# Mixture layers in units of two tiles: first matmul from split parts with 256 rows moving

## The diff under test

Where an expert has two tiles left they are taken together as one unit. Its hidden layer is three float32r products (w1_hi x x_hi, w1_hi x x_lo, w1_lo x x_hi) with 256 rows moving; for that the parts of w1 are made once for an expert, and those of x once for a unit. An odd tile of an expert comes first, alone, in plain float32, and so do the first two tiles of a phase. The output stays as it was, one tile after the other. Rows are loaded, transposed, routed and scattered for two tiles in each unit, an odd one's second tile being padding. The weight slots are two instead of four, and a slot is refilled as soon as its raw weights have been used for the last time; the ring of rows is replaced with one buffer of two tiles.

```diff
-    RING = 4
-    WSLOT = 4
+    WSLOT = 2
+    UNIT = 2 * P
...
+        w1_hi, w1_lo = sb("w1_hi", [P, DC, F]), sb("w1_lo", [P, DC, F])
+        xT_hi, xT_lo = sb("xT_hi", [P, 2, DC, P]), sb("xT_lo", [P, 2, DC, P])
+        hT_hi, hT_lo = sb("hT_hi", [P, FC * UNIT]), sb("hT_lo", [P, FC * UNIT])
...
+        PAIR_BANK, ONE_BANK = 1, 3
+        xTp = ps[:, 0:2, :]
...
+                p, slot, behind = ph[phase], e % WSLOT, e + WSLOT
+                free = sp.value_load(tab(phase, T_FREE, e), min_val=FIRSTS, max_val=NT)
+                if behind < E:
+                    tiles = sp.value_load(tab(phase, T_N, behind), min_val=0, max_val=NT)
+                reload(slot, LOADS * phase + e // WSLOT + 1)
+                sp.wait_ge(p.w2_split, free * 4)
+                sp.sem_inc(carried, 1)
+                sp.wait_ge(p.h_ready, free * 4)
+                sp.sem_inc(carried, 1)
+                sp.wait_ge(p.w1_split, 4 * (e + 1))
+                if behind < E:
                     sp.sem_inc(carried, 1)
                     with sp.If(tiles > 0):
-                        load_w(sp, phase, e + WSLOT, slot, 2 * phase + 2)
+                        load_w(sp, phase, behind, slot)
                     with sp.Else():
                         sp.sem_inc(w1_loaded[slot], 16)
                         sp.sem_inc(w2_loaded[slot], 16)
                 else:
-                    load_w(sp, 1, slot, slot, 3)
+                    load_w(sp, 1, behind - E, slot)
...
+                def load_rows(t):
+                    for i, row in enumerate((T_ROW, T_ROWB)):
+                        at = pool.value_load(tabs[phase][0:1, row, ds(t, 1)], min_val=0, max_val=TAIL)
+                        pool.dma_start(xb[:, i, :], queues[phase][ds(at, P), :]).then_inc(p.loaded, 16)
...
+                        pool.wait_ge(p.loaded, t * 32 - 32)
                         carry()
-                        load_rows(row_of(t + RING), ds(t % RING, 1))
+                        take_rows(t, slice(0, 2), xb[:, :, kept])
+                        pool.wait_ge(p.x_transposed, t + 1)
+                        carry()
+                        load_rows(t + 1)
...
+                def split_w1(slot, e):
+                    for n in range(4):
+                        dve.wait_ge(p.w1_hi_ready, e * 4 + (n + 1))
+                        vec.tensor_tensor(w1_lo[:, n, :].bitcast(f32r), w1s[slot][:, n, :], w1_hi[:, n, :], ALU.subtract).then_inc(p.w1_split, 1)
...
+                def split_x(t):
+                    dve.wait_ge(p.x_copied, t + 1)
+                    vec.tensor_tensor(xT_lo[:, :, :, :].rearrange("p i c t -> p (i c t)").bitcast(f32r),
+                                      xTp.rearrange("p i n -> p (i n)"), xT_hi[:, :, :, :].rearrange("p i c t -> p (i c t)"),
+                                      ALU.subtract).then_inc(p.x_split, 1)
...
+                def begin_unit(t, slot):
+                    first_unit = dve.value_load(tabs[phase][0:1, T_FIRST, ds(t, 1)], min_val=0, max_val=1)
+                    finish_behind(t)
                     dve.sem_inc(carried, 1)
-                    return (dve.value_load(tabs[phase][0:1, T_SLOT, ds(t + 1, 1)], min_val=0, max_val=WSLOT - 1),
-                            dve.value_load(tabs[phase][0:1, T_FIRST, ds(t + 1, 1)], min_val=0, max_val=1))
-                def split_next(t, slot, first_tile):
-                    with dve.If(first_tile > 0):
-                        split_w2(ds(slot, 1), t * 4 + 4)
+                    with dve.If(first_unit > 0):
+                        split_w2(slot, t * 4)
                     with dve.Else():
                         dve.sem_inc(p.w2_split, 4)
...
+                def two_tiles(t):
+                    if phase == 0:
+                        find_begun(count2[:, 0:1])
+                    split_h(t, 0, 2)
+                    split_h(t, 1, 2)
+                    if phase == 0:
+                        route_begin(t)
+                    split_h(t, 2, 2)
+                    if phase == 0:
+                        route_end(t)
+                    split_h(t, 3, 2)
...
+                with dve.Fori(0, LOADS) as eo:
+                    for slot in range(WSLOT):
+                        begin, tiles = packed_of(dve, phase, eo, slot)
+                        with dve.If(tiles > 1):
+                            split_w1(slot, eo * WSLOT + slot)
+                        with dve.Else():
+                            dve.sem_inc(p.w1_split, 4)
+                        with dve.If((tiles & 1) > 0):
+                            t = dve.snap(begin).with_bounds(min_val=FIRSTS, max_val=NT - 1)
+                            chain_from(t)
+                            dve.sem_inc(p.x_split, 1)
+                            begin_unit(t, slot)
+                            one_tile(t)
+                            assert chain[2] == chained, chain[2]
+                        with dve.If(tiles > 1):
+                            with dve.Fori(0, tiles >> 1) as te:
+                                t = dve.snap(te + (begin + (tiles & 1))).with_bounds(min_val=FIRSTS, max_val=NT - 1)
+                                chain_from(t)
+                                split_x(t)
+                                begin_unit(t, slot)
+                                two_tiles(t)
...
+                def round_x(t):
+                    act.wait_ge(p.x_transposed, t + 1)
+                    sc.activation(xT_hi[:, :, :, :].rearrange("p i c t -> p (i c t)").bitcast(f32r),
+                                  xTp.rearrange("p i n -> p (i n)"), ACT.Copy).then_inc(p.x_copied, 1)
...
+                def begin_unit(t, slot, eo):
+                    first_unit = act.value_load(tabs[phase][0:1, T_FIRST, ds(t, 1)], min_val=0, max_val=1)
+                    act.wait_ge(p.tile_done, t * 2 + 2)
+                    with act.If(first_unit > 0):
+                        act.wait_ge(w2_loaded[slot], weights_loaded(phase, eo))
+                        act.sem_inc(carried, 1)
+                        split_w2(slot)
+                    with act.Else():
+                        act.sem_inc(p.w2_hi_ready, 4)
...
+                with act.Fori(0, LOADS) as eo:
+                    for slot in range(WSLOT):
+                        begin, tiles = packed_of(act, phase, eo, slot)
+                        with act.If(tiles > 1):
+                            split_w1(slot, eo)
...
+                def transpose_x(t, ahead_of=None):
+                    if ahead_of is None:
+                        pe.wait_ge(p.first_loaded[t], 16)
+                        srcs = [firsts[phase][t]]
                     else:
-                        pe.wait_ge(p.xq_copied, value)
-                    for c in range(DC):
-                        last = tr(xTp[:, c, :], src[:, c * P:(c + 1) * P], ident[:, :])
+                        pe.wait_ge(p.loaded, ahead_of * 32)
+                        srcs = [xb[:, i, :] for i in range(2)]
+                    for i, src in enumerate(srcs):
+                        for c in range(DC):
+                            last = tr(xTp[:, i, c * P:(c + 1) * P], src[:, c * P:(c + 1) * P], ident[:, :])
                     last.then_inc(p.x_transposed, 1)
-                def transpose_y(value, p=p):
+                def transpose_y(value, tiles, p=p):
...
+                    for i in range(2):
+                        for c in range(DC):
+                            last = tr(yTp[tiles][:, i, c * P:(c + 1) * P], y2[:, i, c * P:(c + 1) * P], ident[:, :])
...
-                        last = mm(lgTp[own, :], wg2[:, c, :], y2T[:, c, :], start=True, stop=True)
+                        last = mm(lgTp[own, :], wg2[:, c, :], y2T[:, :, c, :], start=True, stop=True)
...
+                    for i in range(2):
+                        last = mm(lg2p[:, i, :], lgTs[:, i * P:(i + 1) * P], gather, start=True, stop=True)
+                    last.then_inc(p.logits, 1)
...
+                def hidden_pair(js):
+                    for j in js:
+                        for c in range(DC):
+                            for n, (w_, x_) in enumerate(((w1_hi, xT_hi), (w1_hi, xT_lo), (w1_lo, xT_hi))):
+                                last = mm(ps[:, PAIR_BANK + j // 2, j % 2 * UNIT:(j % 2 + 1) * UNIT], w_[:, c, j * P:(j + 1) * P].bitcast(f32r),
+                                          x_[:, :, c, :].bitcast(f32r), start=(c + n == 0), stop=(c == DC - 1 and n == 2))
+                        if j % 2 == 1:
                             last.then_inc(p.h_ready, 1)
-                def values_of(js):
+                def values_of(js, tiles=1, i=0):
...
+                def two_tiles(t, e):
+                    pe.wait_ge(p.x_split, t + 1)
+                    carry()
+                    pe.wait_ge(p.w1_split, e * 4 + 4)
+                    carry()
+                    hidden_pair(range(0, 2))
+                    if phase == 0:
+                        transpose_y(t, 2)
+                        hidden_pair(range(2, 4))
```

(146 more changed lines are left out.)

397 lines of the change are left out of this document (166 added, 231 removed).

## The program it belongs to

```python
# attention, blockwise causal, then two mixtures of experts (N=2304, D=512, E=8, F=1024)
x = attn(q, k, v)                                  # (2304, 512)
# first mixture: the best expert of each row, at most capacity = 576 rows for an expert
e = argmax(x @ w_gate);  gate = softmax(x @ w_gate)[e]
out1[kept] = gate * (maximum(x @ w1[e], 0) @ w2[e])   # rows that are not kept: 0
# second mixture: rows with x @ w_skip > 0 only, the others pass through
e = argmax(x @ w_gate2); gate = softmax(x @ w_gate2)[e]
out2 = x + gate * (maximum(x @ w1b[e], 0) @ w2b[e])
```

## Baseline

| what | value |
|---|---|
| median time of 3 runs | 661.75 us |
| profiled execution: its own time is its span | 661.8 us |
| PE busy | 642.2 us (97%) |
| DVE busy, ACT busy, POOL busy | 370.6, 268.5, 214.9 us |
| hidden layer L1567, PE busy (w and w_last) | 159.5 + 86.3 us, 2048 records |
| output L1575, PE busy (three products) | 104.6 + 100.3 + 99.9 us, 768 matmuls |
| one quarter of w2 rounded by ACT (L1303) / its rest by DVE (L1090) | 1.05 / 1.27 us, x48 |
| one 128x512 part of h by ACT (L1308) / DVE (L1096) | 0.59 / 0.69 us, x64 |
| finish of a tile by DVE (L1124) | 0.75 us |
| share of the chain that ended last: PE | 82% |
| granted clock of TensorE | 0.994 |

### Its profile

How to read it: one execution, slowest core, us unless ns; L and a number is a source line. 1 busy time by engine, 2 the same in 40 slices (tenths; PEclk the granted TensorE clock), 3 DMA queues, 4 the chain that set the end, 5 groups by cost and what they waited for, 6 DMA issues and landing times.

```text
span 661.8 us, 16469 instructions
## 1 busy us (share of the span) xinstructions
PE 642.2 (97%) x5360; PEld 561.3 (85%) x5361; DVE 370.6 (56%) x1033; ACT 268.5 (41%) x657; POOL 214.9 (32%) x336
## 2 busy tenths in 40 slices
PE   7999999999999999999999999999999999999997
PEld 6788777777778888999888889987889998999996
DVE  4887998997887533377444366335611561411144
ACT  4676666666652122255221144224121542321142
POOL 6654457457340322232222223221212321121112
PEclk7999999999999999999999999999999999999999
DMA  7845747536321658113511078850482789411101
GB/s 245 216 160 169 263 152 225 185 122 198 113 75 52 173 182 311 33 39 105 222 32 32 32 285 323 348 222 35 149 326 66 301 327 370 160 48 48 32 18 35
DMA packets 30621, 106.38 MB, mean 161 GB/s; under 512 B 7214, under 2 KB 7726, under 8 KB 28017
## 3 DMA queue, kind: packets, MB, share of 16 engines
q1 hardware_dynamic: 20512, 81.55, 34.8%
q0 software_dynamic: 8912, 22.36, 10.2%
q10 hardware_dynamic: 1152, 1.87, 0.9%
HBM read 83.96 MB, written 28.63 MB: 170 GB/s over the span
## 4 chain that ended last, share of the span: by engine, by line
PE 82%; DVE 7%; DMA 4%; issue 3%; POOL 2%; ACT 1%; ACTq 0%; POOLq 0%; DVEq 0%
PE ps L1567 32%; PE ps L1575 25%; PE ps L1472 6%; PE ps L1416 5%; PE ps L1447 4%; PE ps L1479 3%; DVE negmax L827 2%; DMA rows<-queue 2%; PE ps L1539 2%; PE ps L1407 2%; PE ps L1545 1%; PE ps L1440 1%; PE ps L1553 1%; DMA queue<-pad 1%; ACT probs L1242 1%
## 5 line engine op out<-in xcount | busy, mean ns | idle before, releaser
L1567 PE MATMUL ps<-xT,w 128*128 128x128 f32 x1344 | 159.5, 276 | 1.2 <-issue 1.0
L1567 PEld LDWEIGHTS ps<-xT,w 128*128 128x128 f32 x1344 | 155.2, 192 | 5.0 <-issue 3.0
L1575 PE MATMUL ps<-w_hi,hT_hi 128*128 128x512 f32 x256 | 104.6, 409 | 1.2 <-DVE hT_lo L1096 1.2
L1575 PE MATMUL ps<-w_lo,hT_hi 128*128 128x512 f32 x256 | 100.3, 392 | 0.0
L1575 PE MATMUL ps<-w_hi,hT_lo 128*128 128x512 f32 x256 | 99.9, 390 | 0.0
L1242 ACT ACTIVATE probs<-ps,negmax 128x128 f32<-128x128 f32 (+3 forms) x128 | 66.1, 525 | 50.6 <-DVE negmax L827 50.5
L1567 PE MATMUL ps<-xT,w_last 128*128 128x128 f32 x704 | 86.3, 277 | 0.0
L1567 PEld LDWEIGHTS ps<-xT,w_last 128*128 128x128 f32 x704 | 82.3, 192 | 3.0 <-issue 2.2
L1308 ACT ACTIVATE hT_hi<-ps 128x512 fp32r<-128x512 f32 x64 | 38.0, 593 | 115.1 <-PE ps L1567 115.1
L1096 DVE SCALAR_TENSOR_TENSOR hT_lo<-ps,hT_hi 128x512 fp32r<-128x512 f32 x64 | 44.2, 691 | 63.2 <-ACT hT_hi L1308 60.3
L544 POOL DMA_INDIRECT out<-xs,idxo x32 | 37.4, 1168 | 110.7 <-DVE xs L1129 103.2
(11 more groups left out here) (190 smaller groups left out, 964.7 us busy)
## 6 DMA issues: line engine op xcount, KB each, us to landing
w2all<-in_moe_w SPq DMA_DIRECT2D x10, 2048.0 KB, 13.3
w<-in_moe_w SPq DMA_DIRECT2D x7, 2048.0 KB, 8.3
rows<-queue POOLq DMA_DIRECT2D x36, 257.0 KB, 3.0
w2all<-in_moe_w SPq DMA_DIRECT2D x16, 512.0 KB, 6.9
w<-in_moe_w SPq DMA_DIRECT2D x12, 512.0 KB, 4.7
w_last<-in_moe_w SPq DMA_DIRECT2D x3, 2048.0 KB, 9.2
vn<-in_v SPq DMA_DIRECT2D x16, 320.0 KB, 3.1
out<-pad SPq DMA_DIRECT2D x4, 1152.0 KB, 7.8
```

The costliest lines, as they stand in the source:

```text
L1567: last = mm(hTp[j // 4][:, j % 4, :], w1s[slot][:, c, j * P:(j + 1) * P], xT[:, c, :], start=(c == 0), stop=(c == DC - 1))
L1575: last = mm(yp, h_[:, j, :].bitcast(f32r), w_[:, j, :].bitcast(f32r), start=(j + n == 0), stop=(j == FC - 1 and n == 2))
```

## Measured

Run time went up by 11.4%.

| | before | after |
|---|---|---|
| median time, 4 runs each | 662.83 us | 738.01 us (737.49 to 739.04) |
| ratio | | 1.114, 95% interval 1.110 to 1.117: slower |
| span of the profiled execution (its own time) | 661.8 us (663.4 us) | 735.9 us (737.5 us) |
| granted clock of TensorE, mean, as a share of full speed | 0.994 | 0.947 |
| PE busy | 642.2 us (97%) | 647.4 us (88%) |

The page after, first the clock and DMA rows in 40 slices, then the costliest groups on PE (busy, mean ns of one; idle before, releaser). Lines are numbered anew: L1650 is the plain hidden layer, L1660 the three products, L1670 the output, L1619 the transposes of rows to come.

What follows compares the result with a forecast made beforehand. TensorE was taken as the bound: 25 us saved less about 12 us of padding leaves 13; 7 us of new waits and 2 us at the end leave about 4 to 5 us net gain, so 657 us, range 647 to 670.

Steps and rivals of the forecast that it cites:

- The PE work removed: Pairs' hidden layer on TensorE: 11.5 us of products instead of 14.3 us, 2.8 us saved for each of 9 pairs, 25 us.
- The padding added: Lone tiles carrying a padded one on PE: 5.3 us of row transposes, 6.4 us of y with logits, together about 12 us.
- The new waits: PE waiting on w1 splits, two-tile finishes and later weights: 7 us in all, plus 2 us at the end.
- the splits: w1 split once per expert with a pair, 3.90 us of ACT and four times about 1.27 us of DVE; hidden behind a pair.
- the double finish: DVE finishes two tiles where it finished one, within the 7 us; 2 us more at the end for second finish and scatter.
- late weights: Two weight slots let weights come later; no size of its own, counted within the 7 us of new waits.
- My allowance of about 2 us behind a lone tile: At a w1 split behind a lone tile, with 5.5 us of outputs, PE waits perhaps 2 us.
- The other side: Small units leave DVE and ACT behind: 23 units each wait about 0.8 us more, near 675 us; slower by over 0.5%: 0.27.

## Looking back

### Why the prediction was wrong: the arithmetic held, the waits did not

I predicted 657 us, in 647 to 670 us, and the kernel took 738.0 us.

**Main cause.** The change put one buffer of rows where a ring of four had been, and two weight slots where four had been. The one buffer is free only after the finish of the unit before, two scatters and a copy, so the next unit's rows are asked for when PE is about to need them. PE waited for them 39.8 us in five waits, up to 11.7 us each; four of these, 32.1 us, stand behind the one buffer, and 7.7 us are the first rows of the second mixture. With a second row buffer, from which ScalarE copies the rows to the place that PE reads, the kernel took 702.8 us: 35 of the 75 us come back. Weight traffic makes the waits longer: 4 MB of weights are asked for as a slot comes free, and at 571.6 us that was 1.4 and 2.7 us ahead of the two row loads, the second of which then took 10.4 us to land. With one row buffer but hardly any weight traffic in the second mixture such a load landed in 3.2 us, and the kernel took 711.7 us. The two remedies overlap; together they gave 692.9 us. The change moved no more weights than before, 28 matrices of 2 MB in both, but 14 instead of 10 of them in the second mixture; how much of this four slots would have avoided was not tried.

The second buffer does not bring back all. PE was still idle 49 us after 200 us, against 8 us before: at the start of the second mixture (8.9 us), at the entry of lone tiles (10.6 us), for split rows (7.2 us) and for the finish of the tile before (6.3 us), to name the largest.

The 16 DMA engines were 95% busy, at 375 GB/s, while PE waited there for the rows, which GpSimd had issued, behind weights that SyncE had issued. By the Trainium skill, page "DMA: Bandwidth & Descriptors", section "Issuing engines are not separate DMA queues", loads started by different engines run on the same 16 DMA engines and interleave; the trace agrees, with 10.4 us beside the weights against 3.2 us without them.

**The PE work removed: right.** I put 11.5 us for a pair's products by a line through the spacing at 288 and 512 columns; it measured 11.51 us, against 14.3 us for two plain layers. That it fits so closely is partly luck of rounding: from 0.13 and 0.229 us the line gives 0.116 us for 256 columns, or 11.1 us a pair, and I rounded up to 0.12. 9 pairs and 14 lone tiles were the right count too: 288 matmuls of each product are 9 x 32. Saved: 24.9 us.

**The padding added: right.** I put 12 us. The row transposes are 184 records instead of 136, which is 12 more tiles at 0.44 us, 5.3 us. The transposes and logits of y are 7 x 0.44, plus 12 x 0.57 - 17 x 0.36, plus 12 x 0.36 - 17 x 0.12, or 6.1 us. Together 11.4 us.

**The new waits: wrong, and this is the failed step.** The prediction named the splits, the double finish and late weights and said "I take 7 us for all that". PE's idle time grew by 68.7 us. The load of rows had no term in the sum at all, though the diff showed a single buffer whose load comes after the copy out of it; with 39.8 us of waits it was the largest. What the sum had named came to about 16 us instead of 7: the split rows 5.2, the finish 6.2, late weights 2.5, the parts of h 2.4. The distance of the load from its use shows why rows were late: a lone tile of the second mixture needs the next rows 8.5 us after it starts (7.14 us of hidden layer and 1.4 us of output), while in the one that starts at 564.0 us the two row loads went out 9.0 and 10.2 us after its start. So even a landing of 3 us leaves a wait of 4 to 5 us, and 4.4 us is what the waits without weight traffic measured. In the first mixture PE waited for no rows of this buffer.

**The clock: a term that was missing.** By work alone PE should have been busy 452.8 - 24.9 + 11.4 = 439 us after 200 us; it was busy 459 us. The other 20 us go with a lower granted clock, 0.96 in the first mixture and 0.90 in the second against 1.00 before: after an 11.6 us wait the granted clock was 0.50, which is the lower of the two levels of 1.2 and 2.4 GHz, eight transpose records took 1.97 us instead of 0.87 us, and 18 output matmuls 5.65 us instead of 4.11 us. In the pair's products from 592.3 us on it was 1.00 again. With hardly any weights moving, the 4.4 us wait ended in the same way: a granted clock of 0.50 and eight transpose records in 1.97 us. The Trainium skill, page "TensorE: Matmul & The Clock Gate", section "What's actually happening", says that the throttled state is the default and activity releases it; the trace agrees, with 0.50 behind the wait and 1.00 in the products. So these waits were paid for more than once.

**The first layer's products: their gain is eaten in place.** With two row buffers, and weights requested without waiting at experts that have no tiles, the kernel took 695.6 us with products and 694.9 us with plain pair layers, although the products save PE 2.30 us a pair against that form, 20.7 us for the 9 pairs. After 200 us PE was busy only 14.6 us less with products, as work behind its waits ran slower (24 products in 5.46 us that otherwise take 2.87 us), and it was idle 14.6 us more. The idle time is spread over a wait for the split rows (7.2 us), the gaps at the entry of lone tiles (5.0 us more), the finish, which stands behind the split of w1 on VectorE (2.7 us more), and rows (2.0 us more); the plain form waits 3.0 us elsewhere. The plain form also holds its weight slots longer, so the price of the splits by themselves is not shown, only the sum. My allowance of about 2 us behind a lone tile was too small: one such wait was 5.1 us.

**The other side.** The sentence on the strongest way to be slower blamed DVE and ACT and gave 675 us. It had the sign and a mechanism that the runs show, in the smaller part; it was 63 us short, as the larger part, the rows, was not in it.

**Open.** The best time that keeps the products and all weights is 695.6 us, with two row buffers and early requests of weights, still 34 us above before. About 12 us of its PE gaps are of the kind where the profile shows no releaser, at the entry of a lone tile's code. In the changed kernel, with one row buffer, the gap near 543 us was 5.3 us with the DMA engines full and 3.1 us with hardly any weights moving, so traffic is part of it. In the 3.1 us the DMA engines moved only one packet of 0.02 MB, of the instruction queue, so the rest may be the load of the lone tile's code; no run tested that. Nor were three or four slots: the parts of w1 alone are as large as one slot.

### What to carry to other kernels

When a change frees memory by giving up buffers, price each load by its new distance from its use: write down which instructions must end before it can be issued, what else is on the DMA engines then, and when PE reads the data. A stage where PE has no gaps has no slack that the profile shows; a gap that is opened there is paid in full, and one of several us was paid again here, in work at half clock behind it. And a matmul form that saves TensorE time needs its splits priced on the engine that also stands in the chain between units, in the shortest unit.

### What the runs showed of the hardware

- float32r matmuls with 256 columns moving took 0.12 us each, 96 in 11.51 us at a granted clock of 1.00, close to the line through 0.13 us at 288 and 0.229 us at 512 columns. Plain float32 with 256 rows moving takes 13.81 us for the same layer, 0.5 us less than two times 128 rows.
- A load of 257 KB took 3.1 us in the median of 42 and 3.2 us with hardly any weights moving, but 10.4 us when 4 MB had been asked for 2.7 us earlier.
- After PE had stood idle for 11.6 us the granted clock was 0.50, and eight transpose records took 1.97 us instead of 0.87 us; after 4.4 us, with hardly any weights moving, it was 0.50 and 1.97 us too.
- Spreads were small, and larger with two row buffers (699.9 to 705.5 us in 4 runs) than in the changed kernel (737.5 to 739.0 us).
